# Second product of the first expert layer as seven block products, their operand sums made beside the first product

### What does this kernel compute?

```python
def _moe_ref(x, w_gate, w_val, w_out):          # 2304x512, 512x1536, 512x1536, 1536x512
    g = x @ w_gate
    silu = g * (1.0 / (1.0 + np.exp(-g)))
    val = x @ w_val
    return (silu * val @ w_out).astype(np.float32)

def _moe2_ref(x, w_in, w_out):                  # 2304x512, 512x2048, 2048x512
    h = x @ w_in
    g = h * (1.0 / (1.0 + np.exp(-1.702 * h)))
    return (g @ w_out).astype(np.float32)
...
    x = _moe_ref(x=x, **moe_kwargs)
    return _moe2_ref(x=x, **moe2_kwargs)
```

### Which lines change?

The second product is made for three groups of 768 tokens. In each group the hidden tiles (12 rows by two halves of the tokens) and the weights are taken as blocks of two by two, and seven products of sums of blocks (B11, T1, T2, B21, T3, T4, B22, six operands each) give the four output blocks. That is 3 groups x 7 products x 6 operands x 2 row blocks x 3 matmuls = 756 matmuls of 128x384. Three of the seven operands are hidden tiles themselves; the four others (T1 to T4) are differences of tiles, made in the unit that makes the tiles: on VectorE for units 0 and 1, on GpSimd for units 2 to 17. Each unit stores seven tiles of 192 KB in place of four, and the second product loads 126 in place of 72. The sums of the weights are made on VectorE and GpSimd before the second product, and the splits of the weights partly inside it. ScalarE copies partial sums out of PSUM (`take2`), and VectorE combines them (`c2`). The ring of loaded tiles has six places and that of split ones five, in place of four; the ring of gates has two in place of four. The hidden tiles and sums of a unit share six places, whose reuse waits for the sums and stores of the unit before (`c_place`, `t2_sum`).

```diff
-B1_TILES, B_TILES = 72, 168
+B2_TILES = 96
+PAIRS1 = 6
+OPS1 = 3 * OPS * PAIRS1
+HS1, HH1 = 6, 5
+T_DVE = 2
...
-    hid1 = nc.dram_tensor("hid1", [F1, P, B * S], F32, kind="Internal").ap()
+    hid1 = nc.dram_tensor("hid1", [3, OPS, PAIRS1, P, HB], F32, kind="Internal").ap()
...
+        hs_more = at("hs_more", 208384, [P, HS1 - HS_RING, HB])
+        hh = at("hh", 86016, [P, HH1, 2, HB], F32R)
...
+        B11, T1, T2, B21, T3, T4, B22 = range(OPS)
+        SLOT_OF = {B11: 0, T2: 0, B22: 1, B21: 2, T4: 2, T3: 3, T1: 4}
+        def slots(n):
+            found = list(range(6))
+            for _ in range(n):
+                a, b, c, d, e, f = found
+                found = [f, e, a, b, d, c]
+            return found
+        STORES = collections.Counter()
+        STORED = {}
+        for n in range(N1):
+            for st in (B11, B22, B21, T1, T2, T3, T4):
+                slot = slots(n)[SLOT_OF[st]]
+                STORES[slot] += 1
+                STORED[n, st] = slot, 16 * STORES[slot]
+        def stored1(n, st):
+            slot, count = STORED[n, st]
+            return hid_stored[slot], count
+        def t2_made(n, k):
+            return (t2_dve, 4 * n + k) if n < T_DVE else (t2_pool, 4 * (n - T_DVE) + k)
+        def operand(g, st, i):
+            return (g * OPS + st) * PAIRS1 + i
+        def step_end(g, st, r):
+            if r == 0:
+                return m2_done, OPS * g + st + 1
+            return op_done, operand(g, st, PAIRS1 - 1) + 1
+        def hs1(o):
+            slot = o % HS1
+            return hs[:, slot] if slot < HS_RING else hs_more[:, slot - HS_RING]
+        def chunk(c):
+            return slice(c * PAIRS1 // 2, (c + 1) * PAIRS1 // 2)
...
+            def store_op(n, st):
+                _, J, g = place(n)
+                if st in (B11, B22, B21):
+                    sp.wait_ge(hid_made, 4 * n + (B11, B22, B21).index(st) + 1)
+                else:
+                    sp.wait_ge(*t2_made(n, (T1, T2, T3, T4).index(st) + 1))
+                sp.dma_start(hid1[g, st, J], v_ring[:, slots(n)[SLOT_OF[st]]]
+                             ).then_inc(stored1(n, st)[0], 16)
...
-            def second_mid(m):
-                _, c, f, _ = tile_of(m)
...
+            STEPS2 = ((D_BANK, True), (F_BANK, True), (D_BANK, False), (E_BANK, True),
+                      (D_BANK, False), (G_BANK, True), (F_BANK, False))
...
+            def second_mid(g):
+                for st, (bank, start) in enumerate(STEPS2):
+                    for i in range(PAIRS1):
+                        o = operand(g, st, i)
+                        pe.wait_ge(hh_lo, o + 1)
+                        if g == 0 and i % (PAIRS1 // 2) == 0:
+                            pe.wait_ge(w2_lo, 2 * st + (1 if i == 0 else 2))
+                        for r in range(2):
+                            if i == 0:
+                                mid_room(g, st, r)
+                            at_c = (bank + r) * BANK
+                            col = slice(r * P, (r + 1) * P)
+                            last = three(psum[:, at_c:at_c + HB], w2_h[st][:, i, col],
+                                         w2_l[st][:, i, col], hh[:, o % HH1, 0], hh[:, o % HH1, 1],
+                                         start and i == 0, i == PAIRS1 - 1)
+                            if r == 0 and i == PAIRS1 - 1:
+                                last.then_inc(m2_done, 1)
+                        last.then_inc(op_done, 1)
...
+            def hh_lo1_op(o):
+                dve.wait_ge(hh_hi, o + 1)
+                nc.vector.tensor_tensor(hh[:, o % HH1, 1], hs1(o), hh[:, o % HH1, 0], ALU.subtract
+                                        ).then_inc(hh_lo, 1)
...
+            def w2_lo_op(st, c):
+                dve.wait_ge(w2_hi, 2 * st + c + 1)
+                if st == 1:
+                    dve.wait_ge(w2_sum_pool, c + 1)
+                elif st in (2, 3):
+                    dve.wait_ge(w2_sum_pool, 3 + c)
+                nc.vector.tensor_tensor(w2_l[st][:, chunk(c)], w2[st][:, chunk(c)],
+                                        w2_h[st][:, chunk(c)], ALU.subtract).then_inc(w2_lo, 1)
+            def c2(g, q, r):
+                dh, th = ((0, 0), (1, 1), (1, 0), (0, 1))[q]
+                st, bank, s_at = ((3, E_BANK, 0), (1, F_BANK, 4), (5, G_BANK, 4), (6, F_BANK, 2))[q]
+                dst = x_half(2 * g + th, dh)[:, r]
+                dve.wait_ge(*step_end(g, st, r))
+                dve.wait_ge(s2_taken, 6 * g + s_at + r + 1)
+                at_c = (bank + r) * BANK
+                m = psum[:, at_c:at_c + HB].rearrange("p (c s) -> p c s", c=2)
+                side = (u2 if q == 3 else s1u3)[:, r].rearrange("p (c s) -> p c s", c=2)
+                if q == 2:
+                    nc.vector.tensor_tensor(dst, side, m, ALU.subtract).then_inc(c2_made, 1)
+                else:
+                    nc.vector.tensor_tensor(dst, m, side, ALU.add).then_inc(c2_made, 1)
+            def second_mid(g):
+                for st in range(OPS):
+                    for i in range(PAIRS1):
+                        if operand(g, st, i) >= HH1:
+                            hh_lo1_op(operand(g, st, i))
+                        if g == 0 and st < 5 and i in (0, 2):
+                            w2_lo_op(st + 2, i // 2)
+                        if i == 4:
+                            if st == 0 and g:
+                                c2(g - 1, 3, 0)
+                                c2(g - 1, 3, 1)
+                            elif st >= 4:
+                                c2(g, st - 4, 0)
+                                c2(g, st - 4, 1)
+                        if g == 2 and st >= 2 and i == 3:
+                            x_lo_op(3, st - 2)
+            def t2_sum(n, k):
+                a, b, c, d, e, _ = slots(n)
+                if k == 0:
+                    dve.wait_ge(hid_made, 4 * n + 4)
+                    if n:
+                        dve.wait_ge(*stored1(n - 1, T3))
+                    out, plus, minus = e, d, a
+                elif k == 1:
+                    dve.wait_ge(*stored1(n, B11))
+                    dve.wait_ge(*t2_made(n, 1))
+                    out, plus, minus = a, b, e
+                elif k == 2:
+                    dve.wait_ge(*t2_made(n, 1))
+                    out, plus, minus = d, b, d
+                else:
+                    dve.wait_ge(*stored1(n, B21))
+                    dve.wait_ge(*t2_made(n, 2))
+                    out, plus, minus = c, a, c
+                nc.vector.tensor_tensor(v_ring[:, out], v_ring[:, plus], v_ring[:, minus],
+                                        ALU.subtract).then_inc(t2_dve, 1)
...
             def c_place(n, q, r):
+                if n < N1 and r == 0:
+                    if 4 * n + q >= 2:
+                        dve.wait_ge(hid_made, 4 * n + q - 1)
+                    return g_ring[:, q % 2]
+                if n < N1:
+                    if q == 0 and n >= 2:
+                        dve.wait_ge(*stored1(n - 2, T4))
+                    elif q and n:
+                        held, last_sum = ((T1, 2), (T2, 4), (B22, 3))[q - 1]
+                        dve.wait_ge(*stored1(n - 1, held))
+                        dve.wait_ge(*t2_made(n - 1, last_sum))
+                    return v_ring[:, slots(n)[q]]
                 i = tile(n, q, r)
-                if n < N1 and r == 0:
-                    return g_ring[:, i % 4]
                 done, count = stored(i)
                 if count > 16:
                     dve.wait_ge(done, count - 16)
-                if n == N1 and q >= 2:
-                    dve.wait_ge(x_lo, OPS * 4 + 6)
+                if n == N1 and q >= 1:
+                    dve.wait_ge(x_lo, OPS * 4 + min(q + 4, 6))
...
-                nc.vector.tensor_tensor(v_ring[:, v_slot(i)], v_ring[:, v_slot(i)],
-                                        g_ring[:, i % 4], ALU.mult).then_inc(hid_made, 1)
...
             def besides(n, k):
                 if OPS * n + k in X_STEP:
                     x_lo_op(*X_STEP[OPS * n + k])
-                if n == N1 - 1 and k < 4:
-                    wm_lo_op(k)
-                if n in (N1 - 1, N - 1) and k >= 3:
-                    hh_lo_op((0 if n == N1 - 1 else B1_TILES) + k - 3)
+                if n == N1 - 2 and k in (3, 4, 5, 6):
+                    w2_sum_op((k - 3) // 2, (k - 3) % 2)
+                if n == N1 - 1:
+                    if k in (1, 2):
+                        w2_lo_op(0, k - 1)
+                    if k >= 3:
+                        hh_lo1_op(k - 3)
+                if n == N - 1 and k >= 3:
...
                     finish_tile(n - 1, 3)
+                    if n <= T_DVE:
+                        for k in range(3):
+                            t2_sum(n - 1, k)
                 besides(n, 1)
                 c_11(n, 0)
                 c_11(n, 1)
                 besides(n, 2)
+                if 0 < n <= T_DVE:
+                    t2_sum(n - 1, 3)
                 if n < N1:
```

(173 more changed lines are left out.)

269 lines of the change are left out of this document (126 added, 143 removed).

### What does the profiler show before the change?

How to read it: one execution, slowest core, us unless ns; L and a number is a source line. 1 busy time by engine, 2 the same in 40 slices (tenths; PEclk the granted TensorE clock), 3 DMA queues, 4 the chain that set the end, 5 groups by cost and what they waited for, 6 DMA issues and landing times.

```text
span 1057.4 us, 18762 instructions
## 1 busy us (share of the span) xinstructions
PE 1035.1 (98%) x6162; PEld 965.0 (91%) x6162; DVE 558.5 (53%) x1233; ACT 571.4 (54%) x1280; POOL 447.3 (42%) x434
## 2 busy tenths in 40 slices
PE   7999999998899999999999999999999999999998
PEld 5888888887899999999999999999999988888886
DVE  6888888888985444444553434346223342222221
ACT  5888888897655344443633334376555743223331
POOL 7777878897665043250623302073431840000000
PEclk9999999999999999999999999999999999999999
DMA  6322232220112312215153432134444454344442
GB/s 172 71 55 54 65 69 53 53 46 23 48 63 93 115 58 100 93 61 197 67 155 96 131 91 90 44 120 140 165 159 156 161 189 133 103 126 127 126 127 66
DMA packets 128051, 107.33 MB, mean 102 GB/s; under 512 B 66672, under 2 KB 121968, under 8 KB 127856
## 3 DMA queue, kind: packets, MB, share of 16 engines
q1 hardware_dynamic: 124336, 101.49, 31.6%
q10 hardware_dynamic: 3648, 4.98, 1.4%
HBM read 68.69 MB, written 37.75 MB: 101 GB/s over the span
## 4 chain that ended last, share of the span: by engine, by line
PE 87%; DVE 6%; issue 3%; POOL 1%; ACT 1%; DVEq 0%; DMA 0%; SPq 0%; POOLq 0%; ACTq 0%
PE psum L568 27%; PE psum L570 26%; PE psum L569 26%; PE psum L631 3%; PE psum L603 3%; DVE pT_l L939 2%; PE psum L544 2%; DVE xop L1029 1%; DVE prob L948 1%; POOL prob L1556 0%; DVE negmax L948 0%; DVE rowsum L959 0%; POOL phi_s L1524 0%; DMA beta_b<-in_beta_dram 0%; DVEq L945 0%
## 5 line engine op out<-in xcount | busy, mean ns | idle before, releaser
L568 PE MATMUL psum<-xop,wop 128*128 128x384 f32 x840 | 281.1, 335 | 4.7 <-ACT u L1350 2.9
L570 PE MATMUL psum<-xop,wop 128*128 128x384 f32 x840 | 280.6, 334 | 0.0
L569 PE MATMUL psum<-xop,wop 128*128 128x384 f32 x840 | 280.6, 334 | 0.0
L1035 DVE TENSOR_TENSOR hh<-hs,hh 128x384 fp32r<-128x384 f32 x168 | 111.6, 673 | 200.1 <-ACT hh L1344 199.8
L1344 ACT CAST hh<-hs 128x384 fp32r<-128x384 f32 x168 | 86.1, 513 | 211.8 <-PE psum L570 200.5
L568 PEld LDWEIGHTS psum<-xop,wop 128*128 128x128 f32 x840 | 157.7, 188 | 6.3 <-issue 6.3
L569 PEld LDWEIGHTS psum<-xop,wop 128*128 128x128 f32 x840 | 157.7, 188 | 0.0
L570 PEld LDWEIGHTS psum<-xop,wop 128*128 128x128 f32 x840 | 157.7, 188 | 0.0
L1580 POOL TENSOR_TENSOR wop<-wst,wop 128x512 fp32r<-128x512 f32 x60 | 80.5, 1362 | 89.4 <-ACT wop L1244 89.3
L568 PE MATMUL psum<-wo,hh 128*128 128x512 f32 x288 | 112.1, 389 | 0.0
L570 PE MATMUL psum<-wo,hh 128*128 128x512 f32 x288 | 112.1, 389 | 0.0
(11 more groups left out here) (156 smaller groups left out, 2052.0 us busy)
## 6 DMA issues: line engine op xcount, KB each, us to landing
hid<-v_ring SPq DMA_DIRECT2D x168, 192.0 KB, 1.9
hs<-hid SPq DMA_DIRECT2D x168, 192.0 KB, 2.4
wst<-in_moe_w_in_dram SPq DMA_DIRECT2D x10, 512.0 KB, 4.6
out_dram<-yo ACTq DMA_DIRECT2D x18, 256.0 KB, 3.1
q_in<-in_q_dram SPq DMA_DIRECT2D x32, 128.0 KB, 2.4
v_in<-in_v_dram SPq DMA_DIRECT2D x32, 128.0 KB, 2.2
wo_raw<-in_moe_w_out_dram SPq DMA_DIRECT2D x16, 256.0 KB, 3.4
k_in<-in_k_dram SPq DMA_DIRECT2D x30, 128.0 KB, 2.4
```

The source lines that it names most:

```text
L568: nc.tensor.matmul(dst, ah, bh, start=start, stop=False, skip_group_check=True)
L569: nc.tensor.matmul(dst, ah, bl, start=False, stop=False, skip_group_check=True)
L570: return nc.tensor.matmul(dst, al, bh, start=False, stop=stop, skip_group_check=True)
L1035: nc.vector.tensor_tensor(hh[:, slot, 1], hs[:, slot], hh[:, slot, 0], ALU.subtract).then_inc(hh_lo, 1)
```

### How long did it take before?

| what | before |
| --- | --- |
| time, median of 3 (lowest to highest) | 1060.78 us (1059.7 to 1061.31) |
| the profiled execution's own time | 1059.22 us |
| span of its profile | 1057.4 us |
| TensorE matmul busy | 1035.1 us (98%), 6162 instructions |
| VectorE busy | 558.5 us (53%) |
| ScalarE busy | 571.4 us (54%) |
| GpSimd busy | 447.3 us (42%) |
| chain that ended last: TensorE matmul | 87% of the span |
| hidden tiles stored, and loaded again | 168 each, 192.0 KB, 1.9 and 2.4 us to landing |

### What was expected?

TensorE was taken to bound both products. Gains of 18.7 us (matmuls) and 1 us (junction), against costs of 2.5, 1.5, 1 and 1 us, gave -13.7 us, to 1047 us; range 1043 to 1055 us in 8 cases of 10.

### What happened to the run time?

New time over old: 1.0044, so close to no change.

The kernel after the change takes 1064.84 us (median of 7 runs, 1062.42 to 1067.02); the kernel before, run beside it, 1059.92 us (7 runs). The ratio is 1.0044, with a 95% interval of 1.0032 to 1.0057. The profiled execution took 1065.26 us, its span is 1063.5 us.

The account below looks back on a forecast made before the run.

Parts of the forecast that it names:

- A matmul costs 0.1727 us, and the 108 that go are worth 18.7 us: Second product on TensorE: matmuls go from 864 to 756 at 0.1727 us each, a gain of 18.7 us.
- four costs: Set against the gain: sixth-operand stall 2.5 us, following steps 1.5, later x sums 1, waits on reused places 1.
- splits at the start of the second product: VectorE reaches the sixth operand 7.6 us after the junction, behind four weight splits, TensorE at 5.2: a 2.5 us stall.
- splits in its following steps: Steps after the sixth operand: VectorE has 6.6 us of work for 6.2 us of TensorE; 1.5 us lost.
- late x sums: End of the second product: the last x splits come there, so the next stage's x sums start later, 1 us.
- waits on reused places: An allowance of 1 us for waits on reused places.
- Between the first and the second product 1 us may come back: Junction at 527 us, 1.4 of 4 us idle: fewer weight casts before the first hidden tiles may give back 1 us.
- A split of a hidden operand at 0.77 us, a weight split at 0.96 us: VectorE in the second product: 126 operand splits at 0.77 us against TensorE's 1.04 per operand; ten first-group weight splits at 0.96.
- GpSimd's sums fit, 1.05 us each: Operand sums cost GpSimd 4.2 us per 14.5 us unit; it was busy 14.55 of 61 us, so they fit.
- The strongest way to a slower kernel: Combinations wait for GpSimd's previous-unit sums: 16 units at 1.5 us, 24 us, giving 1071 us; slower by over 0.2%: 0.11.
- At full clock: TensorE's matmuls in both products were priced at full clock, 0.1727 us per 128x384 matmul.

### Why was the prediction wrong?

The prediction was 1047 us, 13.7 us faster; the kernel became 4.9 us slower (1064.84 against 1059.92 us). **The main cause: the change gives VectorE new instructions with two SBUF inputs, ahead of work that TensorE waits for, at two places where GpSimd is working too. There an operand sum took up to 2.08 us in place of 0.55 and a weight split 1.7 us in place of 0.95; TensorE stands still and then runs at half clock. In units 1 and 2 of the first product this costs 11 us, at the start of the second product about 10 us; together more than the 18.7 us that 108 matmuls are worth.** With the eight operand sums of units 0 and 1 left out as instructions, and all else as changed, the kernel took 1055.3 us, 9.5 us less, and unit 3 started 0.7 us late in place of 11.3; with these left out, GpSimd's sums at the start of the second product cut to 8 columns, and the weight splits later in VectorE's list, it took 1050.0 us, 0.8% faster than before the change.

Step by step:

- *A matmul costs 0.1727 us, and the 108 that go are worth 18.7 us.* Right. The spacing in the middle of the second product is the same (284 matmuls in 49 us before and after). With VectorE's eight sums left out, GpSimd's sums for unit 17 cut and the weight splits later, TensorE took 12.6 us less for that product, and its five stops cost 6.1 us: together 18.7.
- *Only four costs stand against it: splits at the start of the second product (2.5 us), splits in its following steps (1.5 us), late x sums (1 us) and waits on reused places (1 us).* This list is the step that failed. The eight sums for units 0 and 1 were named in the description of the change as VectorE's work, and have no term in the sum. Units 1 and 2 are the stretch in which VectorE was busiest already (50.66 of 61 us from 265 to 326 us before the change), and three of the sums stand straight ahead of the unit's first combination. In unit 1 they took 4.65 us, and the split of x behind them 2.01 us; the combination started at 293.84 us and not at 288.92 us as before. ScalarE's activation and, behind it, the copy that frees TensorE's PSUM bank moved with it. TensorE stood still for 4.8 us in unit 1 and 2.0 us in unit 2. From unit 3 on the kernel was 11.1 us late.
- *Between the first and the second product 1 us may come back.* Right for the place, not for the sum: the wait of 1.4 us there went, and from unit 17's last copy to the first matmul of the second product it is 1.05 us shorter; but two waits of 0.7 and 0.3 us came in the last unit, so nothing was won.
- *A split of a hidden operand at 0.77 us, a weight split at 0.96 us; the sixth operand 2.5 us late, 1.5 us after that.* The mechanism (VectorE reaches the sixth operand late, behind four weight splits) was right, the size was not: the wait on the sixth operand measured 5.85 us and all waits on hidden operands 8.7 us, in place of 2.5 and 4, and half clock came on top. 0.77 us is a mean over two cases, 0.55 us with GpSimd idle and up to 2.2 us with it. At the start of the second product GpSimd makes weight sums and the operand sums of unit 17, and the four weight splits took 6.77 us, 1.69 us each. With GpSimd's four sums cut to 8 columns they took 3.57 us, the longest wait fell to 2.65 us and the kernel to 1060.0 us. After the start, with GpSimd nearly idle (6.57 of 49 us busy), VectorE kept up (284 matmuls in 49 us), and of the allowance of 1.5 us for the following steps one wait of 0.8 us was seen.
- *The x sums come later: 1 us.* Right: on TensorE the lag grows from 4.3 to 5.0 us after the first unit of the second layer, with a wait of 0.5 us.
- *GpSimd's sums fit, 1.05 us each, with 1 us for waits on reused places.* Right that they fit: 56 of them took 1.08 us each, and from unit 3 to unit 16 the lag did not change at all, so the 1 us was not needed there. The strongest way to a slower kernel, in which these sums hold each unit for 1.5 us, did not happen; the loss was in the two units whose sums GpSimd does not make.
- *At full clock.* This held in the rows that were read, and not after a stop of TensorE. Windows of the kernel after (stretch, us, busy us and count of PE, PEld, DVE, ACT, POOL, PEclk, DMA share, GB/s):

```profile
290.00:294.00 4.00, 0.66 (x4) 0.34 (x2) 4.00 (x4) 0.00 (x0) 3.92 (x4) 1.00 0.21 74
294.00:298.00 4.00, 2.55 (x8) 2.58 (x9) 1.93 (x4) 2.51 (x6) 2.76 (x3) 0.54 0.32 113
298.00:302.00 4.00, 4.00 (x17) 4.00 (x16) 1.58 (x3) 1.70 (x4) 2.00 (x2) 0.60 0.10 36
...
554.00:556.00 2.00, 0.00 (x0) 0.00 (x0) 2.00 (x2) 1.24 (x3) 1.29 (x1) 0.50 0.00 2
556.00:558.00 2.00, 1.37 (x4) 1.37 (x5) 2.00 (x5) 0.00 (x0) 0.00 (x0) 0.50 0.17 33
558.00:560.00 2.00, 2.00 (x8) 2.00 (x8) 2.00 (x4) 0.70 (x2) 0.00 (x0) 0.50 0.71 208
```

  In both places TensorE stops, and the granted clock is at or near 0.50, the lower of its two levels (1.2 of 2.4 GHz), when it goes on. At half clock matmuls follow each other every 0.32 us in place of 0.17 us. In units 1 and 2 the waits are 6.8 us and the lag is 11.1 us; the 4.3 us between are this. At the start of the second product twelve matmuls ran so, 12 times 0.15 us or 1.8 us. The sum had no term for it.

Why three short sums cost so much is shown by the run in which the eight sums were cut from 384 columns to 8: the kernel took 1061.2 us, a saving of only 3.6 us. Two of unit 1's three sums still took 1.14 and 1.15 us, and each ended 0.03 us after the GpSimd instruction beside it; the third, between two GpSimd instructions, took 0.15 us, as much as with GpSimd idle (0.16 us). The sums of 384 columns in unit 1 ended 0.41 us after a GpSimd instruction each. So here the price is the wait for the GpSimd instruction that is running, and it is paid with 8 columns as with 384. VectorE's combinations, which read one input from PSUM, took 0.55 us in the same stretch whether GpSimd worked or not. In the Trainium skill, the page "SBUF — State Buffer", section "SBUF: two separate sides", states that VectorE and GpSimd have a pair of SBUF ports in common, which one instruction holds for its whole length while the other engine's is blocked, and that VectorE instructions with two SBUF inputs need it against GpSimd instructions that read SBUF. The trace agrees: the ends of VectorE's eight-column sums above follow those of GpSimd's instructions, and the other way round, of GpSimd's four eight-column sums beside VectorE's weight splits the last three took 0.73 to 0.91 us and ended 0.06 us after a split.

The price stood in the trace before the change. At the end of attention two splits of x on VectorE took 2.60 us each beside GpSimd (from 268.52 us), where one takes 0.94 us with GpSimd idle (274.49 us); the combination behind them came late, and TensorE stood still for 2.6 us.

What stays open: the runs left the eight sums out or cut them; that GpSimd could make them in units 1 and 2 without a new wait was not tried. Of the 10 us at the start of the second product, the two edits there gave back 5.4 us together (1055.3 to 1050.0 us). The waits that were left on hidden operands, 4.3 us, stand for 3.4 us behind other VectorE instructions that took 1.3 to 2.2 us beside GpSimd, and for 1.0 us behind four weight casts on ScalarE; this is read from the trace, and no run took these away. How the 10 us divide between slow operations and their place in the list has no single answer: undone alone, either gave back 4 to 5 us.

### What carries over to other kernels?

Price VectorE's SBUF-to-SBUF instructions twice, with GpSimd idle and with GpSimd working (here 0.55 us, and up to 2.2 us, for 128x384), and take a group's mean for neither. When a change moves work off TensorE to engines with "room", walk the in-order list of each engine at the stage's first units and at its junction, where buffers are not yet ahead: room in the mean of a stage says nothing of these. A stop of TensorE can cost more than its own length: here 6.8 us of stops cost 11.1 us, since matmuls went on at half clock.

### What did the hardware show that was not expected?

- An instruction of VectorE with two SBUF inputs and 8 columns took up to 1.69 us beside a working GpSimd, ending with GpSimd's instruction, and 0.16 us beside an idle one; one of 384 columns took 0.55 us alone. So cutting the columns is no way to take such an instruction out of an experiment; leaving it out is.
- The granted clock fell also after stops shorter than 2 us. In unit 2 of the kernel after, one stop of 1.96 us (312.89 to 314.85 us), after more than 11 us of full work, was followed by half clock until 318.2 us. With the weight splits later, TensorE waited 1.7 and then 1.6 us, with one operand's six matmuls between them, and the stretch from 546 to 560 us had 0.88 of full clock. But it does not fall each time: after the stop of 2.6 us at 272.6 us in the kernel before it stayed at 1.00, and so it did after two stops of 1.7 and 1.0 us in the run with the eight sums left out, GpSimd's sums for unit 17 cut and the splits later. With the eight sums only cut and the splits later, two stops of the same lengths were followed by half clock. The runs do not show what decides it.
- In the kernel after, the clock was at 0.50 also at the end of attention (266 to 270 us), in a stretch that the change does not touch and where the kernel before had 1.00. The runs with the weight splits later alone, and with the eight sums left out alone, had 1.00 there too. It cost almost nothing: at full clock TensorE waits 2.6 us shortly after that, for ScalarE's copy behind VectorE's late combination, and at half clock that wait was gone.
